# Forming the inverse of the softmax row sums on GpSimd in place of VectorE

## The edit

VectorE's function `inverse` goes, and with it its two instructions per batch. GpSimd's `normalise` calls an `inverse` of its own, which adds the epsilon and raises the sum to the power -1, since it forms the inverse with a power of a constant column. The column, `minus_one`, is 64 bytes wide per partition.

```diff
--- before.py
+++ after.py
@@ -110,6 +110,7 @@
         q_scale = sb("q_scale", [P, 1], F32)
         g_col = sb("g_col", [P, KT], F32)
         minus_half = sb("minus_half", [P, 1], F32)
+        minus_one = sb("minus_one", [P, 16], F32)
 
 
         with ExitStack() as att:
@@ -177,6 +178,7 @@
         s_setup_v = sem("s_setup_v")
         s_tau = sem("s_tau")
         s_setup_p = sem("s_setup_p")
+        s_minus_one = sem("s_minus_one")
 
         s_q_raw = sem("s_q_raw")
         s_k_raw = sem("s_k_raw")
@@ -874,16 +876,6 @@
                                          op0=ALU.is_ge, op1=ALU.mult,
                                          accum_out=row_sum[:, i:i + 1]).then_inc(s_mask, 1)
 
-            def inverse(s, par, batch):
-
-                a, b = (0, TL + 1) if batch == 0 else (TL + 1, TILES)
-                cols = slice(par * TILES + a, par * TILES + b)
-                dve.wait_ge(s_mask, TILES * s + b + SLOTS)
-                dve.tensor_scalar(row_sum_eps[:, cols], row_sum[:, cols], EPS_SUM, None,
-                                  ALU.add).then_inc(s_sum_eps, 1)
-                dve.wait_ge(s_sum_eps, 2 * s + batch + 1)
-                dve.reciprocal(row_inv[:, cols], row_sum_eps[:, cols]).then_inc(s_inv, 1)
-
             def step(s, par, half, at):
                 for t in range(TILES):
                     if has(at, 0):
@@ -891,11 +883,8 @@
                     if t == 0:
                         if has(at, 1):
                             mask(s - 1, 1 - par, TILES - 1)
-                            inverse(s - 1, 1 - par, 1)
                     elif has(at, 0):
                         mask(s, par, t - 1)
-                        if t - 1 == TL:
-                            inverse(s, par, 0)
                     if has(at, 0):
                         row_thresh(s, par, t)
                     if at == 0 and t == 2:
@@ -978,10 +967,12 @@
         def _(pool):
             pool.memset(ident[:, :], 0.0).then_inc(s_setup_p, 1)
             pool.memset(minus_half[:, :], -0.5)
+            pool.memset(minus_one[:, :], -1.0).then_inc(s_minus_one, 1)
             pool.wait_ge(s_setup_p, 1)
             pool.affine_select(out=ident[:, :], in_=ident[:, :], compare_op=ALU.not_equal, fill=1.0,
                                base=0, pattern=[[-1, P]], channel_multiplier=1).then_inc(s_setup_p, 1)
             pool.wait_ge(s_setup_v, SETUP)
+            pool.wait_ge(s_minus_one, 1)
 
             def split_pair(s, par):
 
@@ -998,8 +989,22 @@
                                    k_stack[par][:, :, 0, :].bitcast(F32),
                                    ALU.subtract).then_inc(s_k_lo, 1)
 
+            def inverse(s, par, batch):
+
+                a, b = (0, TL + 1) if batch == 0 else (TL + 1, TILES)
+                cols = slice(par * TILES + a, par * TILES + b)
+                pool.wait_ge(s_mask, TILES * s + b + SLOTS)
+                hold(pool)
+                pool.tensor_scalar(row_sum_eps[:, cols], row_sum[:, cols], EPS_SUM, 1.0,
+                                   ALU.add, ALU.mult).then_inc(s_sum_eps, 1)
+                pool.wait_ge(s_sum_eps, 2 * s + batch + 1)
+                hold(pool)
+                pool.tensor_tensor(row_inv[:, cols], row_sum_eps[:, cols],
+                                   minus_one[:, 0:1].to_broadcast([P, b - a]), ALU.pow).then_inc(s_inv, 1)
+
             def normalise(s, par, batch):
 
+                inverse(s, par, batch)
                 pool.wait_ge(s_inv, 2 * s + batch + 1)
                 hold(pool)
                 for t in range(*((0, TL + 1) if batch == 0 else (TL + 1, TILES))):
```

## The computation

```python
# batch 4, heads 8, seq 576, head_dim 64; 2304 tokens, d_model 512, d_ff 1536
def _attn_ref(q, k, v, tau):
    scale = 1.0 / np.sqrt(q.shape[-1])
    scores = scale * np.matmul(q, k.transpose(0, 1, 3, 2))
    thresh = np.max(scores, axis=-1, keepdims=True) - tau
    scores = np.where(scores >= thresh, scores, -1000000000.0)
    scores = scores - np.max(scores, axis=-1, keepdims=True)
    attn = np.exp(scores)
    attn = attn / (np.sum(attn, axis=-1, keepdims=True) + 1e-09)
    return np.matmul(attn, v).astype(np.float32)

# x = the heads side by side, one row per token
rms = np.sqrt(np.mean(x * x, axis=-1, keepdims=True) + 1e-06)
xn = x / rms * rms_g
y = (silu(xn @ w_gate) * (xn @ w_val)) @ w_out
out = (silu(y @ w_gate2) * (y @ w_val2)) @ w_out2
```

## Baseline

| | |
|---|---|
| median of 3 runs | 1259.76 us |
| profiled execution, time | 1260.06 us |
| profiled execution, span | 1258.2 us |
| TensorE busy | 1220.9 us, 97% |
| VectorE busy | 538.5 us, 43% |
| ScalarE busy | 453.5 us, 36% |
| GpSimd busy | 278.2 us, 22% |
| chain that ended last | PE 87%; DVE 6%; issue 4%; ACT 1%; POOL 1% |
| of it, L882 (epsilon add) | 3% |
| of it, L873 (mask) | 2% |
| of it, L1016 (scaling) | 1% |

### Profiler output for the unedited kernel

The page is one execution under the profiler, slowest core; times in us unless marked ns, Lnnn a source line. Parts: engine busy times, 40 slices in busy tenths (PEclk is TensorE's granted clock), DMA queues, the critical chain, the costliest instruction groups (busy, mean ns, idle before and its releaser), DMA issues.

```text
span 1258.2 us, 23852 instructions
## 1 busy us (share of the span) xinstructions
PE 1220.9 (97%) x9008; PEld 1135.1 (90%) x9008; DVE 538.5 (43%) x1160; ACT 453.5 (36%) x889; POOL 278.2 (22%) x257
## 2 busy tenths in 40 slices
PE   5899999999999999999999999999999999999998
PEld 4666666666899999999999999999999999999997
DVE  6899999987462222222222226332221212122221
ACT  5787778787532121212122134322121212111120
POOL 4667667665340000000000015320000000000000
PEclk9999999999999999999999999999999999999999
DMA  5355555453421010110101033411001010101011
GB/s 127 99 131 128 132 127 129 119 131 84 112 68 39 2 38 4 34 38 0 38 0 38 0 105 109 130 34 39 15 24 38 0 38 0 38 0 38 0 20 19
DMA packets 114776, 71.05 MB, mean 56 GB/s; under 512 B 62641, under 2 KB 99505, under 8 KB 114737
## 3 DMA queue, kind: packets, MB, share of 16 engines
q1 hardware_dynamic: 114576, 70.21, 21.9%
q10 hardware_dynamic: 160, 0.30, 0.1%
HBM read 47.48 MB, written 14.16 MB: 49 GB/s over the span
## 4 chain that ended last, share of the span: by engine, by line
PE 87%; DVE 6%; issue 4%; ACT 1%; POOL 1%; DMA 0%; SPq 0%; DVEq 0%; POOLq 0%
PE psum L616 16%; PE psum L617 16%; PE psum L618 16%; PE psum L631 8%; PE psum L633 8%; PE psum L632 8%; PE psum L524 5%; PE psum L495 5%; PE psum L545 3%; DVE row_sum_eps L882 3%; DVE probs L873 2%; PE psum L550 1%; ACT probs_t L716 1%; POOL probs L1016 1%; PE psum L574 0%
## 5 line engine op out<-in xcount | busy, mean ns | idle before, releaser
L616 PE MATMUL psum<-xs_hi,w_hi_a 128*128 128x288 f32 x1024 | 303.1, 296 | 0.0
L617 PE MATMUL psum<-xs_lo,w_hi_a 128*128 128x288 f32 x1024 | 302.1, 295 | 0.0
L618 PE MATMUL psum<-xs_hi,w_lo_a 128*128 128x288 f32 x1024 | 301.1, 294 | 0.0
L957 DVE TENSOR_TENSOR h_raw<-silu,psum 128x288 f32<-128x288 f32 x192 | 87.2, 454 | 481.7 <-PE psum L618 462.0
L787 ACT ACTIVATE silu<-psum 128x288 f32<-128x288 f32 x192 | 79.1, 412 | 542.3 <-PE psum L618 542.2
L631 PE MATMUL psum<-h_hi,wo_hi 128*128 128x288 f32 x768 | 227.1, 296 | 0.0
L633 PE MATMUL psum<-h_hi,wo_lo 128*128 128x288 f32 x768 | 226.5, 295 | 0.0
L632 PE MATMUL psum<-h_lo,wo_hi 128*128 128x288 f32 x768 | 226.2, 294 | 0.0
L618 PEld LDWEIGHTS psum<-xs_hi,w_lo_a 128*128 128x128 f32 x1024 | 192.9, 188 | 0.0
L616 PEld LDWEIGHTS psum<-xs_hi,w_hi_a 128*128 128x128 f32 x1024 | 191.9, 187 | 0.4 <-issue 0.4
L617 PEld LDWEIGHTS psum<-xs_lo,w_hi_a 128*128 128x128 f32 x1024 | 192.3, 188 | 0.0
(11 more groups left out here) (68 smaller groups left out, 1564.1 us busy)
## 6 DMA issues: line engine op xcount, KB each, us to landing
k_raw<-kT SPq DMA_DIRECT2D x30, 288.0 KB, 4.5
q_stack<-q_split SPq DMA_DIRECT2D x60, 144.0 KB, 2.5
w_raw<-wg SPq DMA_DIRECT2D x24, 256.0 KB, 4.1
w_raw<-wv SPq DMA_DIRECT2D x24, 256.0 KB, 4.7
w_raw<-wo SPq DMA_DIRECT2D x24, 256.0 KB, 2.8
x_raw<-x SPq DMA_DIRECT2D x8, 576.0 KB, 4.2
y<-sq_y SPq DMA_DIRECT2D x8, 576.0 KB, 3.3
x_raw<-y SPq DMA_DIRECT2D x8, 576.0 KB, 4.1
```

The source lines that it names most:

```text
L616: pe.matmul(dst, w_hi, xs_hi[:, k, :], start=(k == 0), stop=False)
L617: pe.matmul(dst, w_hi, xs_lo[:, k, :], start=False, stop=False)
L618: mm = pe.matmul(dst, w_lo, xs_hi[:, k, :], start=False, stop=(k == KT - 1))
L957: dve.tensor_tensor(h_raw[:, f % 2, :], silu[:, f % 2, :], psum[:, V_BANK + f % 2, 0:CH], ALU.mult).then_inc(s_h, 1)
```

## On the chip

About level: a run takes 0.37% less time than it did.

The changed kernel takes 1255.28 us (median of 6 runs, 1254.64 to 1256.18) against 1259.82 us before (6 runs), a ratio of 0.9963 with a 95% interval of 0.995 to 0.9976. The forecast was 1248.5 us: the direction is right, the gain is 4.5 us and not 11.3. Three of the six executions of the changed kernel took 1254.6 to 1254.8 us and three 1255.8 to 1256.2, for a reason that no run shows; the profiled one, at 1254.68 us, is of the lower group, so that the two profiled executions lie 5.3 us apart and the medians 4.5.

The account below looks back on a forecast made before the run. GpSimd's readiness with the scaled rows was taken to bound the next pair's transposes: eight couples at 1.6 us give 13 us, less 0.7 us for the last pair and a little for the first, about 11 us; 1248.5 us, between 1240 and 1257.

Parts of the forecast that it names:

- The stall: Attention, VectorE: once per pair the epsilon add takes 2.19 us, not 0.17, ending with GpSimd's k_stack subtraction; 3% of the span.
- The term that failed: Attention: next pair's first transposes come about 1.2 us earlier; steps gain 1.1 and 0.5 us, eight couples 13 us.
- 0.7 us for the last pair: End of attention: the last pair's inverse stands alone on the path and costs some 0.7 us more.
- a little: Start of attention: the first pair's inverse also costs slightly more, with no figure given.
- The copies to q_stack: Every second attention step: sent about 2 us later, may hold the next pair's first scores; that step gains 0.5 us.
- The inverse on GpSimd: Attention, before GpSimd's scaling: the power takes 0.85 us, with the add some 1.25 us; scaling starts near 135.8.
- The rival: Attention: GpSimd's two small operations cost 3 us, first transposes wait 0.6 us a pair, 1270 us; slower by over 0.2%: 0.07.

## Review

### Why the prediction was right in direction and wrong in size

**What the kernel gained has two causes of nearly equal size.** With the inverse moved but every other buffer at its old place the kernel took 1257.7 us, 2.0 us less than before; with nothing but 64 unused bytes per partition put where the new column stands it took 1257.4 us, 2.3 us less. The whole change gained 4.5 us. The prediction knew only the first cause and put 11 us on it; what it missed is that TensorE's own work, with ScalarE's copies in it, left only 0.34 us a pair to gain. That the time lies inside its range, 1240 to 1257 us, is luck: without the shift of the buffers it is 1257.7 us.

**The stall: right.** The prediction read VectorE's epsilon add as held by GpSimd's subtraction of k_stack, 2.19 us in place of 0.17. With the add left out, and GpSimd's work unchanged, the period of two pairs fell from 37.07 to 36.41 us. The Trainium skill, "SBUF — State Buffer", section "SBUF: two separate sides", describes this as an exclusive lock on a port pair that VectorE and GpSimd share, held for a whole instruction. The traces agree: the add ends with the subtraction (134.56 and 134.53 us), and 2.05 to 2.20 us is its duration in each of the 14 steps in which it meets the subtraction. VectorE's reciprocal, put in the add's place and started 0.48 us into such a subtraction, took its 0.19 us all the same; so the stall hangs on the operation, and not on the overlap alone.

**The term that failed: 1.6 us for each two pairs, 13 us in all.** It was 0.68 us (37.07 to 36.39), 4.07 us over the twelve steady steps (a step is one pair). The prediction asked how early GpSimd could have the scaled rows ready for the next pair's transposes and took that for the limit. It never added up TensorE's own step, and that was the limit. The forecast's sum does not quite close either: 13 us less 0.7 us for the last pair comes to the 11 us only if the first costs 1.3 us, and it was priced as "a little".

Here is the chain of waits of the changed kernel over one steady step, from 131.1 to 149.3 us (shares by line; then start, duration, what; L526 transposes, L547, L552 and L559 products of the values, L497 scores, L718 ScalarE's copy of a transpose):

```profile
by line: PE psum L526 34.1%; PE psum L547 26.3%; PE psum L497 18.9%; ACT probs_t L718 13.4%; PE psum L552 5.5%; issue 1.5%; PE psum L559 1.5%
...
131.20 0.60 PE psum L526 x4
...
131.83 0.61 ACT probs_t L718
...
132.48 0.66 PE psum L526 x4
133.13 0.52 PE psum L497 x4
133.65 1.12 PE psum L547 x8
134.78 0.60 PE psum L526 x4
...
135.40 0.61 ACT probs_t L718
...
136.05 0.67 PE psum L526 x4
```

The chain holds only TensorE's instructions and, four times a step, ScalarE's copy of a transpose (about 0.61 us) which TensorE needs before it may write the one transpose bank again. There is no VectorE in it and no GpSimd. It sums to the step of 18.20 us, while the old step was 18.54 us on average: only 0.34 us of the 2.4 us that the stall and the reciprocal took from VectorE could ever show in it. The rest became idle time of VectorE. What VectorE waited for from 58 to 277 us, before (columns: engine, tile and line, what it waited for, us in total, times, longest):

```profile
DVE neg_max L858 <- PE psum L495: 15.2, 28, 0.8
```

and after the change:

```profile
DVE neg_max L860 <- PE psum L497: 39.0, 61, 1.1
```

Two runs settle it. With the add left out and nothing put on GpSimd the step is the same, 18.20 us, although GpSimd has 3.7 to 4.7 us to spare before each of its subtractions; so GpSimd is not what holds it. With the first products of the values formed twice, 1.12 us more on TensorE per pair, the step grew by 0.97 us.

**The copies to q_stack: seen rightly, without effect in the steady steps.** SyncE's copies of the split queries were forecast to go out about 2 us later in every second step, and that step to gain only 0.5 us in place of 1.1. They did, by 2.7 us: 9.7 us after the step's first transposes in place of 7.0 (130.77 - 121.05, and 128.81 - 121.83 before). TensorE's scores nevertheless did not wait for them in the steady steps, which now take 18.19 to 18.21 us each (the last 18.26) where long and short ones, about 18.6 and 18.45 us, took turns; the gains are thus about 0.4 and 0.25 us. Only as the steady steps begin does the chain that ended last run over these copies, from 58.2 to 63.96 us, and there TensorE's weight loads waited 0.3 us for them (the waits from 60 to 66 us; PEld is the weight load):

```profile
PEld psum L497 <- DMA q_stack<-q_split: 0.3, 1, 0.3
```

**The inverse on GpSimd: mis-sized, without effect in the steady steps, paid at the ends.** Forecast were 1.25 us for both instructions, the add and the power; from the add to the first scaling they take 1.77 us with five columns and 1.60 with four, since the power takes 1.18 and 1.02 us and each hand-over some 0.2. At the end this cost 0.70 us as forecast (45.16 to 45.86 us from the 15th and last subtraction of k_stack in this form to the first feed-forward product). At the start it cost more than "a little", for there TensorE does wait for the scaling. The first transposes, before:

```profile
28.31 1.11 PE L524 MATMUL psum<-ident,probs 128*128 128x128 f32 x4 [0.83 <-POOL probs L1016]
```

and after the change, where a second wait follows one pair later:

```profile
30.23 1.11 PE L526 MATMUL psum<-ident,probs 128*128 128x128 f32 x4 [2.72 <-POOL probs L1021]
...
48.21 0.65 PE L526 MATMUL psum<-ident,probs 128*128 128x128 f32 x4 [1.31 <-POOL probs L1021]
```

These waits are 4.0 us in place of 0.8, before the change as well as with the add left out. Behind them GpSimd works without a gap, so that the next pair's queries come late too (timeline of the changed kernel):

```profile
30.98 0.20 POOL L998 TENSOR_SCALAR row_sum_eps<-row_sum 128x4 f32<-128x4 f32 x1
31.36 1.02 POOL L1002 TENSOR_TENSOR row_inv<-row_sum_eps,minus_one 128x4 f32<-128x4 f32 x1 [0.18 <-POOL row_sum_eps L998]
...
32.59 2.92 POOL L1021 TENSOR_SCALAR probs<-probs,row_inv 128x576 f32<-128x576 f32 x4 [0.21 <-POOL row_inv L1002]
...
35.48 0.75 POOL L982 TENSOR_SCALAR q_raw<-q_raw,q_scale 128x576 f32<-128x576 f32 x1
...
36.32 1.43 POOL L985 TENSOR_TENSOR q_split<-q_raw,q_split 128x576 fp32r<-128x576 f32 x1
```

The low part of the queries ends at 37.75 us in place of 34.08. Against the kernel without the add, the first two steps are 2.1 us longer (35.83 against 33.72), which eats the 1.6 us that the removed stall brings there (35.29 before). Three kernels whose attention is the same took 34.92, 35.29 and 35.89 us there, so the 0.54 us between before and after is no more than executions differ; the 2.1 us are more. With the inverse moved and the other buffers at their old places the two ends took 36.28 and 45.91 us, without the add 33.72 and 45.12: 3.35 us between them, as much as the distance between the gains of the two kernels, 2.0 and 5.4 us.

**The rival, a time of 1270 us because GpSimd makes the transposes wait:** it did not come about in the steady steps, and its mechanism showed at the start alone, in the 4.0 us above. In the steady steps GpSimd starts its second batch of scaling 2.0 or 4.3 us after the first transposes of the step, in place of 1.0 or 1.6, without TensorE waiting for it, and has the first four rows ready about 0.4 us before the transposes (135.89 + 4 x 0.73 = 138.8 against 139.25). It was closer than the time tells.

**What nobody had looked for: the place of the buffers.** The new column is 64 bytes wide and stands between the weights of the first eight feed-forward tiles and everything behind, among it the inputs that these weights meet. Those tiles ran at 3.20 us each and run at 3.17 us with the column, 3.36 us over the two MLPs; a column of 128 bytes left them at 3.20. The same shift costs 0.7 to 0.9 us at the very end, where from the start of the last transposes to the end of the span it takes 8.1 us in place of 7.2 (8.0 with 64 unused bytes alone, 7.2 with 128). SyncE's issues of the last four stores, before and after, take 2.89 and 3.24 us (3.24 with 64 unused bytes, 2.89 with 128):

```profile
1252.66 2.89 SPq L441 DMA_DIRECT2D out<-sq_y  x4
```

```profile
1246.49 3.24 SPq L443 DMA_DIRECT2D out<-sq_y  x4
```

That the placement is the cause is shown by the two runs with unused columns. That it is the distance between weights and inputs, rather than the place of one of them, is argued and not shown: the first eight tiles' weights did not move, and the last four tiles, whose weights and inputs moved together, ran at 3.17 us in every run. Which of the buffers meet badly was not tried one by one, and why the last stores are slower stays open.

### What to carry to other kernels

A stall on an engine beside the busiest one is worth at most the difference between the step as it is and the busiest engine's own sequence, with the hand-overs that it cannot avoid: add that sequence up first. Here it was 0.34 us of 2.4 in each step. Then price the fill and the drain apart from the steady steps, since there the same added work stands bare: it cost 2.1 us in the first two steps and nothing in the twelve after them. And when a change adds or removes a buffer, run once with an unused buffer of that size alone, or with the new one behind all others: here the shift was half of the result. Leaving out the stalled add, and with it the epsilon, gained 5.4 us and moving it with the inverse to GpSimd 2.0 us, both at the old places of the buffers: look for a form of the stalled instruction that does not stall before moving it.

### What the runs showed of the hardware that was not expected

- TensorE's rate changed with the place of the buffers: 24 products of 288 columns took 3.20 us with the buffers at their old distance or 128 bytes further, 3.17 us with 64 bytes more, about 1 ns per product, with the same granted clock of 1.00 through the MLPs (the full level, 2.4 GHz) in both.
- The last stores to DRAM, from a buffer moved by 64 bytes, ended 0.7 to 0.9 us later after the same last transposes; moved by 128 bytes, not.
- GpSimd's power grows with its few columns: 0.85 us for 96x3, 1.02 us for 128x4, 1.18 us for 128x5, some 0.16 us a column, while its add took 0.20 us for 128x4 and 128x5.
- VectorE's add of 128x5 stood for 2.2 us behind a GpSimd subtraction, and its reciprocal of the same size, 0.48 us into such a subtraction, took 0.19 us.
